# The first block in two halves of 256 tokens, in a fused convolution, MoE1, norm and MoE2 kernel

### What does this kernel compute?

```python
def attention(x, weight_gen):            # x (2, 4096, 192), weight_gen (2, 4096, 8, 7)
    w = exp(weight_gen - max(weight_gen, axis=-1)); w = w / (sum(w, axis=-1) + 1e-9)
    # 7 causal taps; each head scales its own 24 of the 192 columns
    return sum over k of w[..., k] * x[s - 6 + k]

def moe1(x, w_in, w_out, a, b):          # 8192 tokens, 192 -> 2048 -> 192
    h = x @ w_in
    P = a[0] + a[1]*h + a[2]*h*h + a[3]*h*h*h
    Q = 1.0 + abs(b[0])*abs(h) + abs(b[1])*h*h
    return (P / (Q + 1e-6)) @ w_out

def moe2(x, w_gate, w_val, w_out, rms_g):  # 192 -> 1536 -> 192
    xn = x / sqrt(mean(x*x, axis=-1) + 1e-6) * rms_g
    g = xn @ w_gate
    return (g * sigmoid(g) * (xn @ w_val)) @ w_out

out = moe2(moe1(attention(x, weight_gen)))
```

### Which lines change?

For block 0 alone, the convolution, MoE1, the norm and MoE2 are done for tokens 0 to 255 and then for 256 to 511. A PSUM bank still has 512 columns and now holds two chunks of features of one half, so the elementwise instructions keep their size, and each product of `up1`, `gate` and `value` has 256 columns. GpSimd makes the second half's tap products. Weights are loaded and split in another order and in other pieces. The orders of all engines, in the opening and in the loop, and the table of banks are new; in the loop `up1` is at lag 0, and `gate` and `value` end at lag 2 instead of 3.

```diff
 PE_PROGRAM = program("""
-value 1 3, up1 0 1, gate 4 3, down1 8 2, down2 0 3, down1 9 2, up1 1 1, up1 2 1, value 2 3, up1 3 1,
- down1 10 2, down2 1 3, down1 11 2, down2 2 3, value 3 3, gate 5 3, up1 4 1, value 4 3, up1 5 1,
- down1 12 2, down2 3 3, down1 13 2, value 5 3, up1 6 1, gate 6 3, up1 7 1,
-down2 4 3, down1 14 2, down2 5 3, down1 15 2,
-value 6 3, gate 7 3, value 7 3, gate 8 3, up1 8 1, up1 9 1,
-gate 9 3, up1 10 1, down2 6 3, down1 0 1,
-down2 7 3, gate 10 3, value 8 3, value 9 3, gate 11 3, value 10 3, value 11 3, up1 11 1, down2 8 3,
-down1 1 1, xnx 0 2, down2 9 3, down1 2 1, xnx 1 2, down1 3 1, up1 12 1, up1 13 1, up1 14 1, up1 15 1,
-down1 4 1, down2 10 3, xpose 0 0, down1 5 1, down2 11 3, down1 6 1, xpose 1 0, down1 7 1, gate 0 2, gate 1 2,
-value 0 2, gate 2 2, gate 3 2,
+down2 0 2, down2 1 2, gate 4 2, value 3 2, down2 2 2, xpose 0 0, xpose 1 0, down1 8 1, down1 9 1, up1 0 0,
+gate 5 2, up1 1 0, up1 2 0, down1 10 1, up1 3 0, up1 4 0, down1 11 1, gate 6 2, down2 3 2, gate 7 2, value 4 2,
+down1 12 1, up1 5 0, down1 13 1, value 5 2, down1 14 1, up1 6 0, up1 7 0, down1 15 1, gate 8 2, down2 4 2,
+value 6 2, down2 5 2, value 7 2, value 8 2, gate 9 2, up1 8 0, down2 6 2, gate 10 2, down2 7 2, up1 9 0,
+value 9 2, down1 0 0, up1 10 0, value 10 2, up1 11 0, gate 11 2, down1 1 0, down1 2 0, value 11 2, xnx 0 1,
+down2 8 2, down2 9 2, xnx 1 1, up1 12 0, down2 10 2, down2 11 2, up1 13 0, down1 3 0, up1 14 0, down1 4 0,
+gate 0 1, down1 5 0, down1 6 0, value 0 1, gate 1 1, value 1 1, up1 15 0, down1 7 0, gate 2 1, value 2 1,
+gate 3 1,
...
 PE_OPENING = opening("""
...
-up1 13 2 < up1 11 2, down1 5 2, down2 10 0, up1 14 2 < xnx 0 1, xpose 0 3 < up1 12 2, up1 15 2 < xnx 1 1,
...
+up1 0 0 0, up1 1 0 1, half 0 0, up1 2 0 2, up1 3 0 3, half 1 0, up1 4 0 0 < up1 0 0, up1 5 0 1 < up1 1 0,
+up1 6 0 2 < up1 2 0, half 2 0, up1 7 0 3 < up1 3 0, half 3 0, half 4 0, half 5 0, half 6 0, up1 8 0 0 < up1 4 0,
+down1 0 0, down1 1 0, up1 9 0 1 < up1 5 0, up1 10 0 2 < up1 6 0, down1 2 0, down1 3 0, down1 4 0,
+up1 11 0 3 < up1 7 0, up1 12 0 0 < up1 8 0, down1 5 0, up1 13 0 1 < up1 9 0, down1 6 0, down1 7 0,
+up1 14 0 2 < up1 10 0, up1 15 0 3 < up1 11 0, xnx 0 0 0 < up1 12 0, tap 0 1, tap 1 1, tap 2 1, tap 3 1, tap 4 1,
+tap 5 1, tap 6 1, gate 0 0 1 < up1 13 0, gate 1 0 2 < up1 14 0, value 0 0 0 < xnx 0 0, gate 2 0 3 < up1 15 0,
+down1 8 0, up1 0 1 1 < gate 0 0, up1 1 1 2 < gate 1 0, up1 2 1 3 < gate 2 0, down1 9 0, down1 10 0, down1 11 0,
+up1 3 1 1 < up1 0 1, gate 3 0 0 < value 0 0, up1 4 1 2 < up1 1 1, up1 5 1 3 < up1 2 1, down2 0 0, down1 12 0,
+value 1 0 1 < up1 3 1, down1 13 0, value 2 0 0 < gate 3 0, up1 6 1 2 < up1 4 1, down1 14 0, gate 4 0 1 < value 1 0,
+down1 15 0, up1 7 1 3 < up1 5 1, value 3 0 0 < value 2 0, up1 8 1 1 < gate 4 0, down2 1 0, down2 2 0,
+value 4 0 2 < up1 6 1, down2 3 0, xnx 1 0 3 < up1 7 1, up1 9 1 0 < value 3 0, up1 10 1 2 < value 4 0, down1 0 1,
+value 5 0 1 < up1 8 1, gate 5 0 3 < xnx 1 0, down1 1 1, gate 6 0 0 < up1 9 1, down1 2 1, up1 11 1 3 < gate 5 0,
...
-        EARLY, LATE = 4 * P, 10 * P
+        EARLY, LATE = 2 * P, 8 * P
...
-        FIRST = [prod[:, 0, :], prod[:, 1, :], norm_rows[:, ROW:2 * ROW], y_out[:, :, :].rearrange("p j d -> p (j d)"),
-                 conv[:, :, :].rearrange("p j d -> p (j d)"), xn_t, flat[:, :]]
+        def halves_of(tile):
+            return [tile[:, 0:H_ROW], tile[:, H_ROW:2 * H_ROW]]
+
+        PROD = halves_of(prod[:, 0, :]) + halves_of(prod[:, 1, :])
+        FIRST_A = (halves_of(flat) + halves_of(y_out[:, :, :].rearrange("p j d -> p (j d)"))
+                   + halves_of(conv[:, :, :].rearrange("p j d -> p (j d)")) + PROD[0:1])
+        FIRST_B = PROD[1:4] + halves_of(norm_rows[:, 0:ROW]) + halves_of(norm_rows[:, ROW:2 * ROW])
+
+        def half_product(eng, tile, half, k):
+
+            rows, taps = rows_of(k), taps_of(k, 0)
+            a = slice(half * 2 * H, (half + 1) * 2 * H)
+            eng.tensor_tensor(tile[:, 0:2 * DA].rearrange("p (a g) -> p a g", g=GA), rows[:, a, 0:GA], taps[:, a, 0:GA],
+                              ALU.mult)
+            return eng.tensor_tensor(tile[:, 2 * DA:H_ROW].rearrange("p (a g) -> p a g", g=G - GA), rows[:, a, GA:G],
+                                     taps[:, a, GA:G], ALU.mult)
+
+        def half_tokens(half):
+            return slice(half * HALF, (half + 1) * HALF)
+
+        def half_last(half):
+            return dn1[:, half, 2 * P:3 * P]
...
+            def second_half_product(_, n):
+
+                if n == 0:
+                    pool.wait_ge(tap0, K)
+                    pool.wait_ge(own_b, 16)
+                half_product(pool, FIRST_B[n], 1, K - 1 - n).then_inc(tap0_b, 1)
+                if n == K - 1:
+                    pool.wait_ge(tap0_b, K)
+                    zeros(pool, 1)
...
+            def half_rms_inverse(half):
+
+                done, mean, inverse = (ss_ready, mean_ready, rms_ready) if half else (ss_half, mean_half, rms_half)
+                h = slice(2 * half, 2 * half + 2)
+                pool.wait_ge(done, 1)
+                pool.sem_inc(pool_turn, 1)
+                pool.tensor_scalar(MEAN_SQ[:, h], SUM_SQ[:, h], 1.0 / D, EPS_RMS, ALU.mult, ALU.add).then_inc(mean, 1)
+                pool.wait_ge(mean, 1)
+                pool.tensor_tensor(RMS_INV[:, h], MEAN_SQ[:, h], MINUS_HALF[:, h], ALU.pow).then_inc(inverse, 1)
...
+            def half_sum_squares(half):
+
+                if half == 0:
+                    act.wait_ge(xt_ready, 2)
+                act.wait_ge(dn1_done, 8 * half + 8)
+                for j in range(2):
+                    last = act.activation(square[:, 2 * half + j, :], dn1[:, half, j * D:(j + 1) * D], ACT.Square,
+                                          accum_out=SUM_SQ[:, 2 * half + j:2 * half + j + 1])
+                last.then_inc(ss_ready if half else ss_half, 1)
...
+            def half_normalised(half):
+
+                dve.wait_ge(rms_ready if half else rms_half, 1)
+                rows = dn1[:, half, 0:2 * D].rearrange("p (j d) -> p j d", d=D)
+                inverse = RMS_INV[:, 2 * half:2 * half + 2].unsqueeze(2)
+                dve.tensor_tensor(xn_half(half)[:, 0:2 * DA].rearrange("p (j d) -> p j d", d=DA), rows[:, :, 0:DA],
+                                  inverse.broadcast_to([P, 2, DA]), ALU.mult)
+                dve.tensor_tensor(xn_half(half)[:, 2 * DA:H_ROW].rearrange("p (j d) -> p j d", d=DB), rows[:, :, DA:D],
+                                  inverse.broadcast_to([P, 2, DB]), ALU.mult)\
+                   .then_inc(xn_rows if half else xn_half_rows, 1)
...
+            for n in range(5):
                 first_product(n)
-            for k in (3, 5):
-                first_product(k)
-                first_product(k + 1)
-                first_sum(k)
+            first_product(5)
+            first_product(6)
+            first_sum(5)
...
+            def half_first_layer(name, n, m, ah, al, bh, bl, m_ah, m_al, m_b, half):
+
+                t = half_tokens(half)
+                for e in range(2):
+                    f = slice((m + e) * P, (m + e + 1) * P)
+                    o = bank_of(name, 0, n)[:, e * HALF:(e + 1) * HALF]
+                    pe.matmul(o, ah[:, f], m_ah[:, t], start=e == 0, stop=False, skip_group_check=True)
+                    pe.matmul(o, ah[:, f], m_al[:, t], start=False, stop=False, skip_group_check=True)
+                    pe.matmul(o, al[:, f], m_ah[:, t], start=False, stop=False, skip_group_check=True)
+                    pe.matmul(o, bh[:, f], m_b[:, t], start=False, stop=False, skip_group_check=True)
+                    done = pe.matmul(o, bl[:, f], m_b[:, t], start=False, stop=True, skip_group_check=True)
+                return done
...
+            def half_second_layer(banks, acts, w, m, half, first, last):
+
+                for e in range(2):
+                    for j in range(2):
+                        done = pe.matmul(banks[:, half, j * D:(j + 1) * D], acts[:, e * HALF + j * P:e * HALF + (j + 1) * P],
+                                         w[:, m + e, :], start=first and (e, j) == (0, 0), stop=last and e == 1,
+                                         skip_group_check=True)
+                return done
...
+            def first_up1(c):
+
+                half = c // 8
+                if c % 8 == 0:
+                    pe.wait_ge(x_ready, half + 1)
+                elif c == 1:
+                    pe.wait_ge(wlo0, 3)
+                    pe.wait_ge(wlo3, 1)
+                elif c == 4:
+                    pe.wait_ge(wlo, 2)
+                bank_read(0, "up1", c)
+                half_first_layer("up1", c, 2 * (c % 8), up1_ah, up1_al, up1_bh, up1_bl, x_ah, x_al, x_b, half).then_inc(h_ready, 1)
...
+            def half_flip(half, tile, first, last):
+
+                for j in range(2):
+                    pe.matmul(dn1[:, half, j * P:(j + 1) * P], tile[:, j * P:(j + 1) * P], ident[:, :],
```

(203 more changed lines are left out.)

258 lines of the change are left out of this document (140 added, 118 removed), and 3 rows, old and new, of the table BEFORE.

### What did one profiled run look like?

The page is one execution under the profiler, slowest core; times in us unless marked ns, Lnnn a source line. Parts: engine busy times, 40 slices in busy tenths (PEclk is TensorE's granted clock), DMA queues, the critical chain, the costliest instruction groups (busy, mean ns, idle before and its releaser), DMA issues.

```text
span 1397.9 us, 20754 instructions
## 1 busy us (share of the span) xinstructions
PE 1366.4 (98%) x7134; PEld 1230.5 (88%) x7134; DVE 1167.2 (83%) x1563; ACT 1083.6 (78%) x1487; POOL 393.2 (28%) x294
## 2 busy tenths in 40 slices
PE   7878999999999999999999999999999999999999
PEld 6867898898989989989899998989998999998988
DVE  8999979889888888889788888988889888888622
ACT  5987878887787977878897787888778797787521
POOL 3544152413233240423314133240423324000000
PEclk8999999999999999999999999999999999999999
DMA  8400000000100000000000100000000000000000
GB/s 215 110 0 33 1 32 13 32 12 1 43 1 31 11 31 11 0 31 11 31 11 0 43 0 31 11 31 11 0 31 11 31 11 1 12 1 0 12 12 12
DMA packets 13186, 32.40 MB, mean 23 GB/s; under 512 B 1630, under 2 KB 7644, under 8 KB 13144
## 3 DMA queue, kind: packets, MB, share of 16 engines
q1 hardware_dynamic: 12408, 31.65, 7.4%
q10 hardware_dynamic: 736, 0.20, 0.1%
HBM read 25.55 MB, written 6.29 MB: 23 GB/s over the span
## 4 chain that ended last, share of the span: by engine, by line
PE 91%; DVE 6%; ACT 1%; DMA 1%; issue 1%; SPq 0%; POOL 0%; POOLq 0%; ACTq 0%
PE dn L930 40%; PE bank L919 10%; PE bank L920 10%; PE bank L921 10%; PE bank L924 10%; PE bank L925 10%; PE bank L940 1%; DVE num L834 1%; DVE num L847 1%; DVE num L831 1%; DVE num L853 1%; DVE den L832 1%; DVE den L842 1%; DMA num<-in_moe_w_in_dram 1%; PE bank L943 0%
## 5 line engine op out<-in xcount | busy, mean ns | idle before, releaser
L930 PE MATMUL dn<-dn_w,num 128*128 128x192 f32 x2048 | 376.9, 329 | 7.8 <-DVE num L853 7.8
L930 PEld LDWEIGHTS dn<-dn_w,num 128*128 128x128 f32 x2048 | 342.8, 192 | 14.0 <-DVE num L853 8.7
L677 ACT ACTIVATE den<-bank,coef 128x512 f32<-128x512 f32 x256 | 175.7, 686 | 164.5 <-PE bank L925 155.7
L930 PE MATMUL dn<-dn_w,glu 128*128 128x192 f32 x1536 | 279.6, 326 | 0.0
L930 PEld LDWEIGHTS dn<-dn_w,glu 128*128 128x128 f32 x1536 | 255.1, 190 | 4.2
L831 DVE TENSOR_TENSOR num<-num,bank 128x512 f32<-128x512 f32 x256 | 175.0, 683 | 86.4 <-ACT num L679 85.0
L847 DVE SCALAR_TENSOR_TENSOR num<-num,coef,seed 128x1024 f32<-128x1024 f32 x128 | 165.6, 1294 | 49.5 <-ACT seed L700 49.1
L679 ACT ACTIVATE num<-bank,coef 128x512 f32<-128x512 f32 x256 | 199.8, 780 | 0.0
L882 DVE TENSOR_TENSOR glu<-glu,bank 128x512 f32<-128x512 f32 x192 | 131.1, 683 | 75.4 <-PE bank L925 73.7
L617 POOL TENSOR_TENSOR conv<-conv,prod 128x768 f32<-128x768 f32 x70 | 128.3, 1833 | 220.0 <-DVE den L842 101.3
L834 DVE SCALAR_TENSOR_TENSOR num<-num,coef,bank 128x512 f32<-128x512 f32 x256 | 190.1, 743 | 0.0
(11 more groups left out here) (152 smaller groups left out, 2010.7 us busy)
## 6 DMA issues: line engine op xcount, KB each, us to landing
x_in<-in_x_dram SPq DMA_DIRECT2D x14, 960.0 KB
out_dram<-y_out SPq DMA_DIRECT2D x15, 384.0 KB, 2.3
w_blk<-in_weight_gen_dram SPq DMA_DIRECT2D x14, 112.0 KB, 2.0
dn_w<-in_moe_w_out_dram SPq DMA_DIRECT2D x1, 1536.0 KB, 18.4
dn_w<-in_moe_w_out_dram SPq DMA_DIRECT2D x1, 1152.0 KB, 19.6
num<-in_moe_w_in_dram SPq DMA_DIRECT2D x2, 384.0 KB
num<-in_moe_w_in_dram SPq DMA_DIRECT2D x4, 192.0 KB
x_in<-in_x_dram SPq DMA_DIRECT2D x1, 768.0 KB
```

The costliest lines, as they stand in the source:

```text
L677: act.activation(chunk(den, c % 8), h, ACT.Abs, scale=B_RAW[:, 1:2])
L930: done = pe.matmul(banks[:, j // 2, j % 2 * D:(j % 2 + 1) * D], acts[:, j * P:(j + 1) * P], w, start=first and j % 2 == 0, stop=last, skip ...
```

### What were the times without the change?

| | before |
|---|---|
| time, median of 3 (lowest to highest) | 1401.46 us (1399.73 to 1401.82) |
| span of the profiled execution | 1397.9 us |
| TensorE busy | 1366.4 us (98%) |
| TensorE weight loads | 1230.5 us (88%) |
| VectorE busy | 1167.2 us (83%) |
| ScalarE busy | 1083.6 us (78%) |
| GpSimd busy | 393.2 us (28%) |
| chain that ended last | PE 91%, DVE 6%, ACT 1%, DMA 1% |
| longest wait of TensorE, 0 to 200 us | for `horner` (DVE line 834): 12.3 us in 9 waits, the longest 4.3 |

### Did it help?

Change in run time: +1.9%.

| | before | after |
|---|---|---|
| time, median | 1401.64 us (1399.73 to 1401.93) | 1428.12 us (1427.33 to 1428.58) |
| ratio, 95% interval | | 1.019 (1.0176 to 1.0205) |
| span of the profiled execution | 1397.9 us | 1425.5 us |
| TensorE busy | 1366.4 us | 1380.0 us |
| VectorE busy | 1167.2 us | 1229.6 us |

What follows compares the result with a forecast made beforehand. The prediction took TensorE to bound the steady loop and VectorE the opening. Its terms, 10 for the opening + 3 for the earlier start - 4 for halves, gave about 9 us less: 1392 us, range 1381 to 1404.

Steps and rivals of the forecast that it cites:

- the loop's new order, with MoE2 one iteration nearer: Steady loop: the new order of work was taken as neutral, adding nothing to the sum.
- the premise that VectorE's unchanged work takes unchanged time: Opening, 80 to 120 us: VectorE's work is the same, so 10 to 11 of 15 us were counted on.
- The term for the opening: Block 0, 80 to 120 us: earlier MoE2 wins back TensorE's idle time and clock, 10 to 11 of 15 us.
- The 3 us for the earlier start: Opening: an earlier first chunk and second-half products moved from VectorE to GpSimd may bring 3 us more.
- The cost of halves: Block 0: 200 first-layer products each become two of 256 columns, costing 0 to 18 us more; 4 us taken.
- The bound of 0.16 us: Block 0: upper limit for one 256-column product, from eight of 192 columns with weight loads; lower limit 0.115 us.
- The rival named for the other side: 256-column products at 0.16 us, 0.3 us stalls in some 12 iterations: about 1410 us; no own chance, slower overall 0.17.

Runs made afterwards that it cites:

- the paced kernel: Changed kernel, full computation, next block's tap softmax one iteration earlier where engines had slack, four waits setting GpSimd's products beside PSUM reads: 1399.49 us, ratio 0.9985.

### Why was the prediction wrong?

The forecast was 9 us faster, 1392 us; the kernel became 26.5 us slower, 1428.1 us, above the range. The failed step is that the loop's new order, with MoE2 one iteration nearer, was taken as neutral, and with it the premise that VectorE's unchanged work takes unchanged time.

**Main cause.** In the new loop GpSimd does the convolution of a block in one unpaced run, and VectorE, whose instructions with two SBUF operands cannot run beside it, falls behind, and TensorE waits for it. A turn of the loop, one block, grew from 83.15 us by 2.38 us; 2.05 of them went away when GpSimd's work was cut, and 0.33 us stayed. VectorE's busy time rose from 1167.2 to 1229.6 us with the same work. Cutting GpSimd's work of the loop to one column in each group brought the changed kernel from 1428.1 to 1396.4 us, and the kernel before, with the same cut, stayed at 1401.6. With the full work, the tap softmax done a turn earlier and four waits that set GpSimd beside VectorE's PSUM reads, the changed kernel took 1399.5 us; without these four waits 1411.1.

**How the order did it.** The loop still had its four pacing waits. But GpSimd's order now had the norm's `rms` ahead of the taps, and it waited 32.4 us for that in every turn; the largest value and inverse sum of the taps came after that on VectorE, and the flip of x had moved to the head of TensorE's turn. About 29 us (627.8 to 656.5) were left for some 23 us of GpSimd work, counted at the lengths that its instructions have alone, and the steps that the waits named had long been done: no wait of GpSimd for `qy`, `py` or `newton` is left between 560 and 900 us, where before VectorE's steps held it for up to 8.4 us at a time. On an engine that is busy 28% of the time this was not looked for. The page before had a sign of it, 101.3 us of idle time of GpSimd ahead of its sums, ended by VectorE's `den`:

```profile
L617 POOL TENSOR_TENSOR conv<-conv,prod 128x768 f32<-128x768 f32 x70 | 128.3, 1833 | 220.0 <-DVE den L842 101.3
```

An idle time that a wait makes on purpose is a schedule, not slack.

**What the order costs by itself.** The 0.33 us that a turn is longer even with GpSimd's work cut, 3.6 us in 11 turns, is the order's own price; it had been put at nothing too. 0.2 us of it may be a wait of TensorE's weight loads for a `glu`; the rest stays open.

**The term for the opening: right in kind.** Idle time and low clock between 80 and 120 us, 15 us, did go altogether; 10 to 11 had been counted. But elsewhere the opening paid: from 60 to 80 us TensorE was busy 15.5 us at a granted clock of 0.83, where it had been 16.9 at full clock; GpSimd was busy 19.5 of these 20 us. TensorE stood there 3.5 us for the first half's rows, whose `rms` waited on GpSimd behind the splitting of weights; after this idle stretch a flip of eight steps took 1.92 us, later 1.06. Entering the loop, it waited 4.8 us for GpSimd's rows of block 4, again the crowded engine, and the clock of 280 to 320 us was 0.91. Two runs without the loop's trouble give an estimate of what the opening is worth: 5.2 + 3.6 = 9 us with GpSimd's work cut, and 2.2 + 3.7 = 6 us for the paced kernel, where 5.2 and 2.2 are what they were faster than the kernel before (its work cut too, and full), and 3.6 and 3.7 are the 0.33 and 0.34 us that a turn is still longer, eleven times. The forecast had 9. In the changed kernel itself nothing of it was left when the loop ran: its `rms` of block 3 came at 346.39 us, 1.7 us later than before.

**The 3 us for the earlier start: not seen.** The first product came at 15.49 instead of 17.73 us, but the products waited 3.9 us for a weight split on GpSimd at 30.15 us. TensorE's idle time up to 40 us is 10.2 us after, 9.8 before.

**The cost of halves: right in size.** With the clock at full speed, twenty products of 256 columns take 2.40 us from 83.88 us on, 0.12 us each, so that a pair costs 0.013 us more than one of 512 columns at 0.227 (25 of them from 719.81 to 725.48 us before): 2.7 us for 200, and 4 were taken. The bound of 0.16 us was far off.

**The rival named for the other side** had 256-column products at 0.16 us and stalls of 0.3 us in each turn. The first did not come. The second came eight times as large, by the collisions of GpSimd and VectorE, which it did not name; with GpSimd's work cut the new order costs 0.33 us in each turn, close to it.

### What carries over to other kernels?

Before calling a new order of a loop neutral, list for every engine, the idle ones too, what it waits for in one turn, and ask which of these waits still bind when lags move. A wait that paces one engine into another's free time fails silently: the output is right, the waited step is merely long done. And the busy time of an engine with unchanged work is the quickest test: 62 us more on VectorE said where to look.

### What did the runs show of the hardware?

VectorE's `scalar_tensor_tensor` with two operands in SBUF (`den<-den,seed`, 1.22 us) and GpSimd's `tensor_tensor` in SBUF do not run at the same time here. One that starts inside the other takes about its own time and what the other still has to run: started 1.6 us before the end of an add, it took 2.66 us. Instructions with one operand in PSUM (0.68 and 0.73 us) were not touched. The Trainium skill, "SBUF — State Buffer", section "Who interferes with whom", says that a VectorE instruction with two SBUF inputs contends with a GpSimd instruction that reads SBUF, that the lock on the ports they share is exclusive, and that issue order decides who blocks. The trace agrees in both directions: 2.66 instead of 1.22 us on VectorE, 2.41 instead of 1.54 us on GpSimd.

The price of such collisions depends on the order around them: 73.5 us more of busy VectorE cost the old order 12 us, while 62.7 us more went with 31.7 us in the new one (with GpSimd's full work against its work cut), 22.6 of them in the loop's 11 turns.
